# Level operands copied by ScalarE, the second tile's first step moved behind the first tile's last output, and doublings split around sums

## What was changed

There are four parts. ScalarE copies the operands of levels 4 to 6 into `e_rk` (`keep_level`), and VectorE waits for the copy before it rescales in place. TensorE and ScalarE take the first step of tile 1 (`slot(1, 0, 0)`) after the last output of tile 0. The transposed inputs arrive as one transfer with rows of zeros between the two heads, so VectorE's clearing of those rows goes, the load is issued first, and VectorE takes two of the clearings that GpSimd did (the third goes). The doublings of a slot are split in two parts, with the sums of the slot between them; the sums of n = 1 are two instructions in place of four.

```diff
@@ -177,8 +188,7 @@
                 sp.dma_start(nat[:], nat_d[half]).then_inc(S["nat_loaded"], 16)
 
             def load_dt(bt, buffer, par):
-                for a in range(2):
-                    sp.dma_start(buffer[HOFF * a:HOFF * a + HD], dt_d[bt, a]).then_inc(S[f"dt_loaded{par}"], 16)
+                sp.dma_start(buffer[0:ROWS], dt_d[bt]).then_inc(S[f"dt_loaded{par}"], 16)
 
             def load_v(bt, par):
                 sp.dma_start(v_sb[:, par], v_d[bt]).then_inc(S[f"v_loaded{par}"], 16)
...
@@ -260,11 +270,11 @@
                     sp.dma_start(dst, ys[:]).then_inc(S["z_stored"], 16)
 
 
+            load_dt(0, pair_layout(0, 0), 0)
             load_nat(0)
-            sp.wait_ge(S["zeroed"], 2)
-            load_dt(0, pair_layout(0, 0), 0)
             load_weights(0, range(STAGE))
             load_v(0, 0)
+            sp.wait_ge(S["zeroed"], 2)
             sp.wait_ge(S["w_lo_ready"], 2)
             sp.dma_start(nat1_rk, nat_d[1, :, 0:2]).then_inc(S["nat1_loaded"], 16)
             sp.dma_start(nat1_w, nat_d[1, :, 2]).then_inc(S["nat1_loaded"], 16)
...
@@ -372,10 +382,6 @@
 
         @block.gpsimd
         def _(pool):
-            nc.gpsimd.memset(a_sb[:], 0.0)
-            nc.gpsimd.memset(xn[:], 0.0).then_inc(S["zeroed"], 1)
-            nc.gpsimd.memset(state[:], 0.0).then_inc(S["s_updated"], BATCH * PAIRS // 2)
-
             def slot(i, b, s):
                 for ahead, work, n in POOL_SLAB.get(4 * (b % 2) + s, ()):
                     half = 2 * i + b // 2 + ahead
...
@@ -433,10 +439,16 @@
 
         @block.vector
         def _(dve):
-            nc.vector.memset(rkw[HOFF - 32:HOFF], 0.0)
             nc.vector.memset(coef[:], 0.0).then_inc(S["zeroed"], 1)
+            nc.vector.memset(a_sb[:], 0.0).then_inc(S["zeroed"], 1)
+            nc.vector.memset(state[:], 0.0).then_inc(S["s_updated"], BATCH * PAIRS // 2)
 
             flat = coef[:].rearrange("p j i -> p (j i)")
+
+            def level_sums(h, m, j):
+
+                rows = coef[:, j, h:2 * h]
+                return bass.AP(rows.tensor, rows.offset, [rows.ap[0], [2 * h * (SUB + 1), m], [1, h]])
 
             def total(half, n, par, own=False):
 
...
@@ -457,8 +469,8 @@
                               p[:, SUB * HD:SUB * HD + NSUB * HD].rearrange("p (m d) -> p m d", d=HD))
                 elif n == 1:
                     q = p[:, 0:768].rearrange("p (j m i d) -> p j m i d", j=2, m=4, i=2)
-                    for m in range(4):
-                        ins = add(coef[:, 4 * m:4 * m + 2, 4 * m + 2:4 * m + 4], q[:, :, m])
+                    for j in range(2):
+                        ins = add(level_sums(2, 4, j), q[:, j])
                 elif n == 2:
                     q = p.rearrange("p (m j i d) -> p m j i d", m=2, j=4, i=4)
                     for m in range(2):
...
@@ -494,13 +506,9 @@
                 if lv > 0:
                     dve.wait_ge(S["dt_chain"], done)
 
-                whole = buffer[0:ROWS, 0]
-                rk = bass.AP(whole.tensor, whole.offset + h,
-                             [[whole.ap[0][0], ROWS], [PAIRS * C - h, 2], [2 * h, n], [1, h]])
+                rk = level_operands(buffer, lv)
                 if lv >= 4:
-                    if lv == 4 and isinstance(bt, int) and 2 <= bt < BATCH + 2:
-                        dve.wait_ge(S["levels_done"], 2 * (bt - 1))
-                    nc.vector.tensor_copy(e_rk[0:ROWS, par, 6 - lv].rearrange("p x q (m h) -> p x (q m) h", h=h), rk)
+                    dve.wait_ge(S["operands_kept"], 3 * bt + lv - 3)
                 swapped = t.rearrange("p a b -> p b a").unsqueeze(3).broadcast_to([ROWS, 2, n, h])
                 nc.vector.tensor_tensor(rk, rk, swapped, ALU.mult).then_inc(S["dt_chain"], 1)
 
...
@@ -576,8 +584,9 @@
                         gate(1 if last else layer, n + 1, f + 2 - FC)
                     for t, b, s in carried_slots(layer, i, f):
                         update(i + t, b, s)
-                        double(i + t, b, s)
+                        double(i + t, b, s, 0)
                         sums(i + t, b, s)
+                        double(i + t, b, s, 1)
                 if end:
                     dve.wait_ge(S["sum_done"], 2)
                 else:
...
@@ -602,21 +611,24 @@
                 scale(1, pair_layout(0, 1), 0, 1, lv)
             for b in range(BATCH):
                 for s in range(4):
-                    double(0, b, s)
+                    double(0, b, s, 0)
                     if 4 * b + s < 4 * BATCH - 1:
                         sums(0, b, s)
+                    double(0, b, s, 1)
             low_first_x(slice(0, TOK - C), 0, 2)
             low_first_x(slice(TOK - C, TOK), 2, 1)
-            double(1, 0, 1)
+            double(1, 0, 1, 0)
             gate(0, 0, 0)
             update(1, 0, 1)
             sums(0, BATCH - 1, 3)
-            double(1, 0, 2)
+            double(1, 0, 2, 0)
+            sums(1, 0, 2)
+            double(1, 0, 2, 1)
             gate(0, 0, 1)
-            double(1, 0, 3)
+            double(1, 0, 3, 0)
             update(1, 0, 3)
-            sums(1, 0, 2)
             sums(1, 0, 3)
+            double(1, 0, 3, 1)
             layers(dve, ffn)
 
 
...
@@ -652,6 +664,28 @@
                     slot0(gr, b % 2, s // 2)
                 else:
                     slot1(gr, BATCH * i + b, i, b, s // 2)
+
+            def keep_level(bt, buffer, par, lv):
+
+                act.wait_ge(S["dt_chain"], 2 * DOUBLE * bt + 2 * lv)
+                if isinstance(bt, int) and 2 <= bt < BATCH + 2:
+                    act.wait_ge(S["levels_done"], 2 * (bt - 1))
+                nc.scalar.copy(kept_operands(par, lv), level_operands(buffer, lv)).then_inc(S["operands_kept"], 1)
+
+            def keep(i, b, s):
+
+                bt = BATCH * i + b + 1
+                par = (b + 1) % 2
+                if exists(bt, BATCH * TILES):
+                    for _, lv in DOUBLINGS[s][0] + DOUBLINGS[s][1]:
+                        if lv >= 4:
+                            keep_level(bt, rkw[:, par], par, lv)
+
+            def keep_early(bt, levels):
+
+                if bt <= BATCH:
+                    for lv in levels:
+                        keep_level(bt, pair_layout(bt // BATCH, bt % BATCH), bt % 2, lv)
 
             def first_state(gr):
 
...
@@ -732,6 +766,8 @@
                         slot(i + t, b, s)
                     if f < FC - 2 or not end:
                         high_g(*follow[1:])
+                    for t, b, s in carried_slots(layer, i, f):
+                        keep(i + t, b, s)
                     for k in weight_steps(layer, first, last, f):
                         load_later(k)
                 if not end:
...
@@ -749,15 +785,24 @@
                 load_later(k)
             act.wait_ge(S["zeroed"], 2)
             act.wait_ge(S["s_updated"], BATCH * PAIRS // 2)
+            keep_early(0, (4, 5, 6))
+            keep_early(1, (4,))
             slot(0, 0, 0)
+            keep_early(1, (5, 6))
             for gr in range(2 * BATCH):
-                slot((gr + 1) // 8, (gr + 1) // 2 % BATCH, 2 * ((gr + 1) % 2))
+                if gr + 1 < 2 * BATCH:
+                    if gr % 2:
+                        keep_early(gr // 2 + 2, (4,))
+                    slot(0, (gr + 1) // 2, 2 * ((gr + 1) % 2))
+                    if gr % 2:
+                        keep_early(gr // 2 + 2, (5, 6))
+                else:
+                    load_first_x(slice(0, TOK - C), BATCH - 1, "x_early")
                 first_state(gr)
-                if gr == 2 * BATCH - 1:
-                    load_first_x(slice(0, TOK - C), BATCH - 1, "x_early")
                 slot(0, gr // 2, 2 * (gr % 2) + 1)
             high_first_x(slice(0, TOK - C), 2, "x_early")
             load_first_x(slice(TOK - C, TOK), BATCH, "x_loaded")
+            slot(1, 0, 0)
             act.wait_ge(S["prod_ready"], 15)
             act.dma_start(nat[:], nat_d[3]).then_inc(S["nat_loaded"], 16)
             high_first_x(slice(TOK - C, TOK), 1, "x_loaded")
...
@@ -766,8 +811,10 @@
             high_g(0, 0)
             expo(0, 0, 1)
             slot(1, 0, 2)
+            keep(1, 0, 2)
             high_g(0, 1)
             slot(1, 0, 3)
+            keep(1, 0, 3)
             layers(act, ffn)
 
 
...
@@ -913,9 +962,9 @@
 POOL_SLAB = {6: ((2, "product", 0),), 7: ((2, "rescale", 0),), 0: ((1, "product", 1), (1, "rescale", 1)),
              1: ((1, "product", 2),), 2: ((1, "rescale", 2),), 3: ((1, "product", 3),), 4: ((1, "product", 4),)}
 DVE_SLAB = {7: ((2, 0),), 2: ((1, 1),), 3: ((1, 2),), 4: ((1, 3),), 5: ((1, 4),)}
-DOUBLINGS = ((), ((1, 0), (1, 1), (1, 2)), ((1, 3), (1, 4)), ((1, 5), (1, 6)))
-
-EARLY_DOUBLINGS = (((1, 3), (1, 4), (1, 5), (1, 6)), (), ((2, 0), (2, 1), (2, 2)), ())
+DOUBLINGS = (((), ()), (((1, 0), (1, 1), (1, 2)), ()), (((1, 3),), ((1, 4),)), (((1, 5),), ((1, 6),)))
+
+EARLY_DOUBLINGS = ((((1, 3), (1, 4)), ((1, 5), (1, 6))), ((), ()), (((2, 0), (2, 1)), ((2, 2),)), ((), ()))
 
 
```

(25 more changed lines are left out.)

## What the kernel has to compute

```python
for t in range(S):
    kt, vt, rt, wt = (k[:, :, t], v[:, :, t], r[:, :, t], w[:, :, t])
    cur = np.einsum('bhd,bhe->bhde', u[None] * kt, vt)
    y[:, :, t] = np.einsum('bhd,bhde->bhe', rt, state + cur)
    state = wt[:, :, :, None] * state + np.einsum('bhd,bhe->bhde', kt, vt)
...
h = x @ w_in;  g = np.where(h > 0, h, np.exp(np.minimum(h, 0)) - 1);  x = g @ w_out    # layer 0
h = x @ w_in;  g = h * (1 / (1 + np.exp(-h)));                        out = g @ w_out  # layer 1
```

## Where the time went without the edit

| | before |
|---|---|
| median of 3 runs | 1073.32 us (1072.58 to 1077.24) |
| time of the profiled execution | 1072.25 us |
| its span in the trace | 1070.4 us |
| TensorE busy | 963.0 us (90%) |
| VectorE, ScalarE, GpSimd busy | 540.8, 460.6, 606.0 us |
| TensorE busy in 0 to 120 us | 45.37 us |
| TensorE busy in 120 to 560 us (four windows, and 500 to 560) | 79.44 of 90, 82.80 of 90, 96.08 of 100, 96.05 of 100, 57.27 of 60 us |
| TensorE busy in 560 to 1070 us | 505.99 us |
| granted clock in 0:120, 120:210, 210:300, 300:400, from 400 | 0.90, 0.91, 0.94, 0.98, 1.00 |
| ScalarE copy of 128x512 elements (L716) | 0.621 us each |
| GpSimd idle before L319 at 114.01 us | 18.09 us, ended by the load of `nat` |

### One profiled run, no edit

The page is one execution under the profiler, slowest core; times in us unless marked ns, Lnnn a source line. Parts: engine busy times, 40 slices in busy tenths (PEclk is TensorE's granted clock), DMA queues, the critical chain, the costliest instruction groups (busy, mean ns, idle before and its releaser), DMA issues.

```text
span 1070.4 us, 19393 instructions
## 1 busy us (share of the span) xinstructions
PE 963.0 (90%) x6976; PEld 795.2 (74%) x6976; DVE 540.8 (51%) x942; ACT 460.6 (43%) x1037; POOL 606.0 (57%) x422
## 2 busy tenths in 40 slices
PE   0264779899999999999999999999999999999998
PEld 0253658677878787877888888887888888888886
DVE  7996686877668787877764212212122121211211
ACT  2143345555445455545645545544233233332322
POOL 7875779797768769687822234574323333232332
PEclk9997788999999999999999999999999999999999
DMA  8334333425242333434230121231001010010000
GB/s 258 94 74 96 107 116 84 121 67 147 54 125 74 98 91 76 126 64 125 68 73 9 54 98 30 83 114 38 33 0 59 0 59 0 0 59 0 29 1 30
DMA packets 62763, 75.88 MB, mean 71 GB/s; under 512 B 31072, under 2 KB 42720, under 8 KB 61280
## 3 DMA queue, kind: packets, MB, share of 16 engines
q1 hardware_dynamic: 49744, 63.33, 22.3%
q10 hardware_dynamic: 12944, 11.50, 3.8%
HBM read 59.07 MB, written 15.73 MB: 70 GB/s over the span
## 4 chain that ended last, share of the span: by engine, by line
PE 71%; DVE 14%; POOL 5%; issue 5%; DMA 3%; ACT 1%; SPq 1%; POOLq 0%; DVEq 0%; ACTq 0%
PE acc_ps L864 11%; PE acc_ps L868 11%; PE acc_ps L866 11%; PE h_ps L846 10%; PE h_ps L848 10%; PE h_ps L847 10%; DVE rkw L505 4%; PE a_ps L793 3%; DVE coef L452 2%; PE a_ps L825 2%; DVE e_rk L503 2%; DMA rkw<-dt_dram 1%; DVE totals L493 1%; POOL prod L345 1%; PE a_ps L822 1%
## 5 line engine op out<-in xcount | busy, mean ns | idle before, releaser
L401 POOL TENSOR_TENSOR g_lo<-g,g_hi 128x512 fp32r<-128x512 f32 x192 | 250.3, 1304 | 421.3 <-ACT g_hi L716 415.8
L846 PE MATMUL h_ps<-x_hi,win_hi 128*128 128x512 f32 x576 | 227.6, 395 | 11.3 <-DVE x_lo L550 9.4
L864 PE MATMUL acc_ps<-g_hi,wout_hi 128*128 128x512 f32 x576 | 235.3, 409 | 0.1
L716 ACT CAST g_hi<-g 128x512 fp32r<-128x512 f32 x192 | 119.3, 621 | 264.3 <-PE acc_ps L868 215.6
L868 PE MATMUL acc_ps<-g_hi,wout_lo 128*128 128x512 f32 x576 | 227.7, 395 | 0.0
L866 PE MATMUL acc_ps<-g_lo,wout_hi 128*128 128x512 f32 x576 | 227.4, 395 | 0.0
L848 PE MATMUL h_ps<-x_hi,win_lo 128*128 128x512 f32 x576 | 225.7, 392 | 0.0
L847 PE MATMUL h_ps<-x_lo,win_hi 128*128 128x512 f32 x576 | 225.5, 391 | 0.0
L562 DVE TENSOR_TENSOR g<-h_ps,g 128x512 f32<-128x512 f32 x96 | 66.3, 691 | 289.2 <-ACT g L707 289.2
L846 PEld LDWEIGHTS h_ps<-x_hi,win_hi 128*128 128x128 f32 x576 | 109.2, 190 | 38.0 <-issue 12.5
L559 DVE SCALAR_TENSOR_TENSOR g<-h_ps,g 128x512 f32<-128x512 f32 x96 | 65.8, 686 | 133.1 <-ACT g L711 132.8
(11 more groups left out here) (83 smaller groups left out, 1121.1 us busy)
## 6 DMA issues: line engine op xcount, KB each, us to landing
rkw<-dt_dram SPq DMA_DIRECT2D x46, 288.0 KB, 5.1
nat<-nat_dram SPq DMA_DIRECT2D x10, 1152.0 KB, 5.3
stage<-wt_dram SPq DMA_DIRECT2D x20, 384.0 KB, 3.1
v_sb<-v_dram SPq DMA_DIRECT2D x24, 288.0 KB, 5.9
stage<-wt_dram ACTq DMA_DIRECT2D x12, 384.0 KB, 3.4
x_dram<-yt ACTq DMA_DIRECT2D x48, 96.0 KB, 1.8
z_dram<-ys SPq DMA_DIRECT2D x6, 768.0 KB, 4.0
xn<-z_dram SPq DMA_DIRECT2D x6, 768.0 KB, 5.4
```

The lines of the kernel that those rows point to most:

```text
L401: nc.gpsimd.tensor_tensor(g_lo[:, f % 2], g[:, f % 2], g_hi[:, f % 2].bitcast(F32), ALU.subtract).then_inc(S["g_lo_ready"], 1)
L716: nc.scalar.copy(g_hi[:, f % 2], g[:, f % 2]).then_inc(S["g_hi_ready"], 1)
L846: nc.tensor.matmul(h_ps[f % 2][:], win_hi[:, p, c, cols], x_hi[:, c], start=(c == 0), stop=False)
L864: nc.tensor.matmul(acc_ps[m][:], wout_hi[:, f // 2, f % 2, cols], g_hi[:, f % 2], start=(f == 0), stop=False)
```

## On the chip

Run time went up by 3.0%.

The changed kernel is slower by 3.0%: 1106.77 us (median of 4 runs, 1104.78 to 1108.92) against 1072.95 us (median of 4, 1072.11 to 1077.24); the ratio is 1.0302, with a 95% interval of 1.0265 to 1.034. The profiled execution took 1108.92 us, its span is 1107.1 us, 36.7 us more than before.

The account below looks back on a forecast made before the run. The prediction took the change to act where TensorE is short of work: about 6 us gained up to the first feed-forward matmul and 4 us in the carried steps, together 10 of 1073.3 us, giving 1063 us, range 1054 to 1072 us.

Parts of the forecast that it names:

- short of work at the start and in the carried steps: TensorE lacks work up to 111.2 us and, to about 560 us, waits 21.9 us in ten waits for steps' last rescaling.
- The start: Up to the first feed-forward matmul at 111.2 us: that matmul was to come about 6 us earlier.
- The new loads: Start-up: first reduction from 9.94 to about 6 us, VectorE's rescaling at 14.26 us forward by about 3 us only.
- The copies: Before 90 us: VectorE's copies moved to ScalarE were to give a net gain of 2 us.
- The reason that the forecast gives for a small gain: Early steps: at one level of each, VectorE must wait for about 2 us of ScalarE's slot, which stands between the copies.
- The moved first step: Tile 0's last output, computed at 99.80 us, is freed from step 4's levels; most is lost again, 1 us remains.
- The step that failed: Carried steps: VectorE loses some 2.8 us of copies per step and gets back a wait of about 0.6 us.
- the sums of the slot before level 6: Carried steps: VectorE also gets back the slot's sums before level 6; no size was given.
- 4 of the 21.9 us of TensorE's waits: Carried steps: 4 us of TensorE's 21.9 us of waits for the last rescaling were to go.
- The strongest way to the other side: ScalarE and VectorE wait for each other, 3 to 4 us per early step: near 1081 us; slower by over 0.5%: 0.12.

## Afterwards

### Why the prediction was wrong

The prediction was 1063 us, within 1054 to 1072 us; the kernel took 1106.77 us against 1072.95 us, a ratio of 1.0302. The main cause is that the moved copies and the split doublings both made the last rescaling of a step (level 6), for which TensorE waits, later and not earlier: TensorE's waits for it in the carried steps rose from 21.9 to 48.9 us. Two placements did it, each shown by a run that moves it alone. ScalarE's copies stand behind its cast of g (the feed-forward's rounding of g to its high part), which waits for TensorE; with the copies moved ahead of it the kernel took 1079.55 us, 2.4% or 26 us back. And the sums of the slot now stand between level 5 and level 6; with them moved behind level 6 it took 1083.25 us, 2.1% or 23 us back. With both moved it took 1053.32 us, 1.8% less than before.

Point by point:

- That TensorE is short of work at the start and in the carried steps, there for the last rescaling, is right. Its waits for that rose from 21.9 us in 10 waits to 48.9 us in 18. Its busy time rose by 14.7 us for the same matmuls, as the granted clock from 300 to 400 us fell from 0.98 to 0.95 and from 400 to 500 us from 1.00 to 0.95; the forecast had no term for that. With both placements mended the waits are 5.6 us and the clock there is 1.00.
- The start was forecast 6 us earlier, and the first feed-forward matmul came 1.7 us earlier (109.58 against 111.24 us).
  - The new loads were put at 3 us. The first reduction did move from 9.94 to 5.95 us, but the load of `nat` then took 7.7 us to land instead of 5.4, GpSimd's first product began at 9.14 us instead of 6.82, and VectorE's rescaling behind it at 13.80 us instead of 14.26: 0.46 us.
  - The copies were put at a gain of 2 us. With VectorE making them again and nothing else changed the first feed-forward matmul came at 104.29 us, so ScalarE's copies cost about 5 us at the start. The reason that the forecast gives for a small gain shows in the trace: ScalarE, in fixed order, waits 6.25 us for VectorE's level 4 before it serves the slot of the step before, and TensorE idles 5.20 us, to 79.49 us, while ScalarE's copies of that slot end at 79.40 us.
  - The moved first step was put at 1 us, as ScalarE's copies would take most of it. They did: tile 0's last output came 1.8 us earlier (98.03 against 99.80 us). In the two kernels with VectorE's copies it came 6.4 and 9.7 us earlier (93.44 and 90.10 us).
- The step that failed is that VectorE, for 2.8 us of copies that it loses per carried step, gets back a wait of only about 0.6 us. The copies it lost were near that (0.87 us each on average before, three per step), and a copy on ScalarE takes 0.617 us, as estimated. But VectorE waited 44.3 us in 31 waits, 1.43 us each. What counts is not the length of the copy but when ScalarE comes to it: ahead of it in ScalarE's order stands the cast of g, which waits for TensorE's down product. In one step, at 425 us, VectorE waited 1.78 us at level 5 behind such a cast. With the copies ahead of the cast VectorE's waits for them fell to 10.1 us in 14.
- That VectorE also gets back the sums of the slot before level 6 was named, but its size was not put into the sum against the gain. The sums are 1.4 to 1.8 us, they hide a copy of 0.6 us, and they stand on the one stretch that releases TensorE. Moving them behind level 6, and leaving those at level 4 where they were, gave a ratio of 1.0108; moving both gave 1.0091, the same within the intervals.
- That 4 of the 21.9 us of TensorE's waits go had the wrong sign: 27 us were added, and the clock fell with them.
- The strongest way to the other side, ScalarE and VectorE waiting for each other, was the right kind, and its 1081 us too small. It looked mainly at the early steps, which cost about 5 us; the same coupling in the carried steps, closed through TensorE, was the larger part.

The account of the 3.0%, by ratios to the kernel before: with the new loads, the moved first step and the early split, but VectorE's copies and the sums after level 6, 0.9917 (1062.49 us), a gain of 0.8%; the copies moved to ScalarE behind the cast of g, 1.0091, a loss of 1.7% or 19 us, of which about 5 us are at the start; the sums ahead of level 6, 1.0302, a loss of 2.1% or 23 us. The causes aren't independent: with the copies on VectorE the sums ahead of level 6 cost 5.9% (1128.8 us). In the step that was read, they pushed a copy under GpSimd's long product.

ScalarE's copies are not bad in themselves. Ahead of the cast, with the sums after level 6, they give 1053.32 us against the 1062.49 us of VectorE's copies, ratios of 0.982 and 0.9917, although they lose about 5 us at the start. The Trainium skill ("Perfetto Trace Analysis", section "Optimizing Scalar/DVE Operations") says that moving work from VectorE to ScalarE may make sense where VectorE is saturated. Here VectorE was busy for 97.6 of the first 120 us, but for 51% of the whole span, and the place of the moved copy decided: it was worth 1.0% ahead of ScalarE's wait for TensorE, and cost 1.7% behind it.

Waiting and clock can be told apart in the traces. With the copies ahead of the cast the span fell by 29.3 us (1107.1 to 1077.8): TensorE's busy time for the same 6976 matmuls fell by 12.1 us (977.7 to 965.6), its idle time by 17.2 us.

What is left open: why `nat` landed later, since two things changed together: it is issued behind the transposed inputs, and the weights' loads are issued at 1.68 us instead of 5.33. Nor did a run take the loads, the moved first step and the early split apart; what each gave at the start is read from the traces alone.

### What to carry to other kernels

When work moves to an idler engine, look at what stands ahead of it in that engine's order and what that waits for, not at the engine's busy share: here a copy of 0.62 us cost a wait of up to 2.1 us. Put it ahead of any wait for the engine whose start it gates; behind such a wait the two form a loop. And filler work that hides a wait belongs off the stretch that releases the bottleneck: 1.4 to 1.8 us of sums to hide 0.6 us of copy cost 23 us over the kernel.

### What the runs showed of the hardware

A VectorE copy can last as long as the GpSimd instruction beside it. Of the same 112x512 copy, the shortest took 0.43 us and the longest 3.56 us from 120 us on in the kernel with VectorE's copies and the sums ahead of level 6; one of 3.50 us began 0.21 us behind the start of a GpSimd product of 3.43 us and ended 0.28 us after it. ScalarE's 53 copies of that shape in the changed kernel, from 122 to 600 us, took 0.612 to 0.623 us; one of them began at 400.50 us, beside a GpSimd product of 3.47 us that began at 400.55 us. The Trainium skill ("SBUF — State Buffer", section "SBUF: two separate sides") says that VectorE and GpSimd share a pair of ports, and that of a GpSimd instruction and a VectorE instruction in a two-port mode (such as an fp32 copy within SBUF) the one that starts first holds them for its whole length while the other is blocked. The traces agree, with 3.50 us against 0.43 us. In this kernel the price of a VectorE copy thus depends on where it falls in GpSimd's program: the copy that the sums delayed by 1.8 us took 3.1 us longer than the shortest.

TensorE's waits came with a lower granted clock, and so cost more than their length. Timeline of TensorE in the changed kernel, after a wait of 2.64 us:

```profile
403.19 0.41 PE L833 MATMUL a_ps<-ident,rkw 112*128 112x112 f32 x2 [2.64 <-DVE rkw L513]
...
405.39 0.63 PE L911 MATMUL acc_ps<-g_hi,wout_hi 128*128 128x512 f32 x1
406.67 0.63 PE L911 MATMUL acc_ps<-g_hi,wout_hi 128*128 128x512 f32 x1
...
409.61 0.39 PE L893 MATMUL h_ps<-x_hi,win_hi 128*128 128x512 f32 x1
```

The same 128x512 matmul takes 0.63 us where the lower level of 1.2 GHz is granted (0.50 from 405.4 to 408.0 us) and 0.39 us at 2.4 GHz (1.00 from 409.0 to 410.3 us). This does not follow each wait: after the one of 2.24 us before 429.80 us these matmuls went on at 0.39 to 0.40 us from 431.42 us. Over the kernel TensorE's busy time rose by 14.7 us beside 22.0 us of added idle time, two fifths of the loss. For the same 6976 matmuls it was 955.3 us in the kernel with VectorE's copies and the sums after level 6, which idled 105.1 us, and 989.2 us in the one with VectorE's copies and the sums ahead of level 6, which idled 140.2 us.
